# Attention and two MLPs: early values per head in column halves, and a new order of GpSimd's and VectorE's early work

## What was changed

The values of an early pair were one matmul for each half of the keys: both heads' values as 128 stationary columns, both heads' probabilities as 256 moving columns, of which two quarters of the result were used. Now each head has a matmul of its own with 64 stationary columns and 128 moving ones, which writes its 64 rows of the same 128 PSUM columns. ScalarE's copy of x is one instruction of 128 rows, and its semaphore counts one for each pair. On GpSimd the split of pair s-5's x comes ahead of the scaling of pair s, and the split of the second weight block comes after the early pairs. On VectorE the two tests of the far distances come ahead of the branch, and the rest of the far distances one pair earlier.

```diff
--- before.py
+++ after.py
@@ -394,7 +394,7 @@
                         load_values(i + 1)
             with sp.Else():
                 sp.wait_ge(iota_done, 8)
-                sp.wait_ge(setup, NEAR_DONE)
+                sp.wait_ge(setup, NEAR_DONE + 2)
                 load_weights_out(0, 0)
                 load_weights_out(0, 1)
                 for f in range(2, NF):
@@ -513,7 +513,7 @@
 
                 i, hp = divmod(j, KD)
                 hi = xT_hi[:, hp, i * P:(i + 1) * P]
-                pool.wait_ge(x_copied, 2 * j + 2)
+                pool.wait_ge(x_copied, j + 1)
                 pool.tensor_scalar(hi, x_all[:, j % 2], 1.0, 1.0, ALU.mult, ALU.mult).then_inc(early_x_hi, 1)
                 pool.wait_ge(early_x_hi, j + 1)
                 pool.tensor_tensor(xT_lo[:, hp, i * P:(i + 1) * P], x_all[:, j % 2], hi.bitcast(F32), ALU.subtract
@@ -544,15 +544,16 @@
                 for hp in range(KD):
                     make_first_tables(hp)
                 for s in range(AHEAD):
-                    scale_p(s)
-                    if s in (2, 4):
-                        high_w_in(s // 2 - 1)
-                    if s in (3, 5):
-                        low_w_in(s // 2 - 1)
                     if s >= 5:
                         split_early_x(s - 5)
+                    scale_p(s)
+                    if s == 2:
+                        high_w_in(0)
+                    if s == 3:
+                        low_w_in(0)
                 for j in range(AHEAD - 5, AHEAD - 3):
                     split_early_x(j)
+                split_w_in(1)
                 step(1, True)
                 for j in range(AHEAD - 3, AHEAD):
                     split_early_x(j)
@@ -596,7 +597,7 @@
                 pe.wait_ge(k_lo_done, key_parts(j))
                 pe.wait_ge(q_lo_done, j - AHEAD + 1)
                 if j == AHEAD:
-                    pe.wait_ge(x_copied, 2 * (AHEAD - 1))
+                    pe.wait_ge(x_copied, AHEAD - 1)
                 else:
                     pe.wait_ge(max_done, 2 * j)
                 for h in range(2):
@@ -613,7 +614,7 @@
                 if 2 <= j < AHEAD - 2:
                     pe.wait_ge(pt_copied, j - 1)
                 elif j == AHEAD:
-                    pe.wait_ge(x_copied, 2 * AHEAD)
+                    pe.wait_ge(x_copied, AHEAD)
                 elif j > AHEAD:
                     pe.wait_ge(x_lo_done, 2 * (j - AHEAD))
                 dst = ps[:, p_bank(j)]
@@ -629,12 +630,13 @@
                 pe.wait_ge(v_in_s[i % 2], 16 * fills(i)[1])
                 pe.wait_ge(pt_copied, j + 1)
                 if j >= 2:
-                    pe.wait_ge(x_copied, 2 * (j - 1))
-                dst = ps[:, o_bank(j), 0:2 * P]
+                    pe.wait_ge(x_copied, j - 1)
                 for half in halves(j):
-                    mm = pe.matmul(dst, v_in[:, i % 2, half, hp * P:(hp + 1) * P],
-                                   pt_all[:, j % 2, 2 * half * P:2 * (half + 1) * P],
-                                   start=half == halves(j)[0], stop=half == halves(j)[-1])
+                    for h in range(2):
+                        r, c = slice(h * D, (h + 1) * D), slice((2 * half + h) * P, (2 * half + h + 1) * P)
+                        mm = pe.matmul(ps[r, o_bank(j), 0:P],
+                                       v_in[:, i % 2, half, hp * P + h * D:hp * P + (h + 1) * D], pt_all[:, j % 2, c],
+                                       start=half == halves(j)[0], stop=half == halves(j)[-1])
                 mm.then_inc(o_ready, 1)
 
             def weighted_values(j):
@@ -857,10 +859,7 @@
                 act.wait_ge(o_ready, j + 1)
                 if j >= 2:
                     act.wait_ge(early_x_done, j - 1)
-                for h in range(2):
-                    r = slice(h * D, (h + 1) * D)
-                    act.activation(x_all[r, j % 2], ps[r, o_bank(j), h * P:(h + 1) * P], ACT.Copy
-                                   ).then_inc(x_copied, 1)
+                act.activation(x_all[:, j % 2], ps[:, o_bank(j), 0:P], ACT.Copy).then_inc(x_copied, 1)
 
             def split_x(j):
                 i, hp = divmod(j, KD)
@@ -1255,13 +1254,17 @@
             dve.scalar_tensor_tensor(flag[:], count[:, 0:1], float(NGLOB), flag_test[:, 1:2],
                                      ALU.is_le, ALU.mult).then_inc(flag_done, 1)
 
-            def distances_within(c):
+            def distances_tests(c):
 
                 rel, key = tmp[0].bitcast(I32)[:, c], tmp[1].bitcast(I32)[:, c]
-                within, beyond, others = tmp[2][:, c], tmp[3][:, c], tmp[4][:, c]
+                beyond, others = tmp[3][:, c], tmp[4][:, c]
                 dve.tensor_scalar(beyond, rel, count[:, 1:2], BIG, ALU.is_ge, ALU.mult).then_inc(setup, 1)
                 dve.tensor_scalar(others, key, count[:, 0:1], BIG, ALU.is_ge, ALU.mult).then_inc(setup, 1)
                 chain[0] += 2
+
+            def distances_within(c):
+
+                rel, (within, beyond, others) = tmp[0].bitcast(I32)[:, c], (x[:, c] for x in tmp[2:5])
                 dve.wait_ge(setup, chain[0])
                 link(dve.tensor_tensor(beyond, rel, beyond, ALU.max))
                 dve.scalar_tensor_tensor(within, others, count[:, 1:2], beyond, ALU.max, ALU.min).then_inc(setup, 1)
@@ -1269,7 +1272,9 @@
 
             dve.wait_ge(iota_done, 8)
             assert chain[0] == COUNTS_DONE
+            distances_tests(slice(0, P))
             distances_within(slice(0, P))
+            distances_tests(slice(P, 3 * P))
             dve.wait_ge(flag_done, 1)
             fast = dve.value_load(flag[0:1, 0:1], min_val=0, max_val=1)
             at_branch = chain[0]
@@ -1277,11 +1282,11 @@
                 for s in range(AHEAD + 3):
                     if s < AHEAD:
                         negated_scores(s)
+                    if s == 1:
+                        distances_within(slice(P, 3 * P))
+                        assert chain[0] == DISTANCES_DONE
                     if 0 <= s - 1 < AHEAD:
                         inverse_sums(s - 1)
-                    if s == 2:
-                        distances_within(slice(P, 3 * P))
-                        assert chain[0] == DISTANCES_DONE
                     if 0 <= s - 3:
                         copy_early_p(s - 3)
                 for n in range(OVER):
```

## The computation

```
scores = q @ k.T / sqrt(64) - slope[h] * dist         # 2 batches, 8 heads, 768 tokens, 64 per head
a      = softmax(scores where local (96 back) or global (first 8), else -1e9)
x      = (a @ v), heads side by side                  # 1536 x 512
g      = max(0.01 * h, h),  h = x @ w_in              # 512 x 2048
x      = g @ w_out                                    # 2048 x 512
h      = x @ w_in2;  g = P(h) / (Q(h) + 1e-6)         # P cubic, Q with |h| and h*h
out    = g @ w_out2                                   # 1536 x 512, f32
```

## The kernel as it stood

| | |
|---|---|
| median of three runs | 633.26 us |
| the profiled execution's own time | 633.39 us |
| its span | 631.6 us |
| TensorE matmul busy (PE) | 614.9 us, 97% |
| VectorE (DVE) | 440.3 us, 70% |
| ScalarE (ACT) | 363.0 us, 57% |
| GpSimd (POOL) | 464.4 us, 74% |
| chain that ended last, PE lines 692 and 722 | 41% and 40% |
| the same chain, line 820, 510, 862, 635, 519 | 1% each |

### Profiler output for the unedited kernel

How to read it: one execution, slowest core, us unless ns; L and a number is a source line. 1 busy time by engine, 2 the same in 40 slices (tenths; PEclk the granted TensorE clock), 3 DMA queues, 4 the chain that set the end, 5 groups by cost and what they waited for, 6 DMA issues and landing times.

```text
span 631.6 us, 9409 instructions
## 1 busy us (share of the span) xinstructions
PE 614.9 (97%) x2900; PEld 502.5 (80%) x2900; DVE 440.3 (70%) x968; ACT 363.0 (57%) x808; POOL 464.4 (74%) x601
## 2 busy tenths in 40 slices
PE   5999899999999999999999999999999999999997
PEld 3567788888878888888888888888888888888885
DVE  5773676677787677633222289888888888888885
ACT  5673465465565565532212277766676666876664
POOL 5777877887878878877766677676776667766672
PEclk9999899999999999999999999999999999999999
DMA  9465246531211211013322310000010000100001
GB/s 229 142 174 157 72 119 179 166 105 46 68 52 50 69 46 38 2 37 90 105 84 93 97 33 2 0 1 1 1 67 0 2 0 2 66 2 1 1 2 66
DMA packets 63319, 38.95 MB, mean 62 GB/s; under 512 B 8480, under 2 KB 57632, under 8 KB 63264
## 3 DMA queue, kind: packets, MB, share of 16 engines
q1 hardware_dynamic: 61664, 37.51, 20.4%
q10 hardware_dynamic: 1600, 0.79, 0.5%
HBM read 34.08 MB, written 3.15 MB: 59 GB/s over the span
## 4 chain that ended last, share of the span: by engine, by line
PE 89%; DVE 3%; POOL 3%; ACT 3%; issue 1%; DMA 0%; DVEq 0%; ACTq 0%
PE ps L692 41%; PE ps L722 40%; PE ps L623 2%; PE ps L607 2%; ACT arena L820 1%; POOL arena L510 1%; PE ps L650 1%; PE ps L649 1%; PE ps L648 1%; ACT arena L862 1%; PE ps L635 1%; POOL xT_lo L519 1%; DMA counts<-in_sizes_dram 0%; PE ps L590 0%; DVE arena L1088 0%
## 5 line engine op out<-in xcount | busy, mean ns | idle before, releaser
L692 PE MATMUL ps<-xT_hi,wi_lo 128*128 128x512 f32 x384 | 152.4, 397 | 0.0
L692 PE MATMUL ps<-xT_lo,wi_hi 128*128 128x512 f32 x384 | 150.2, 391 | 0.0
L692 PE MATMUL ps<-xT_hi,wi_hi 128*128 128x512 f32 x384 | 149.8, 390 | 0.2 <-POOL xT_lo L519 0.2
L484 POOL TENSOR_TENSOR wi_lo<-w_raw,wi_hi 128x512 fp32r<-128x512 f32 x96 | 124.3, 1295 | 7.8
L496 POOL TENSOR_TENSOR wo_lo<-w_raw,wo_hi 128x512 fp32r<-128x512 f32 x94 | 122.5, 1303 | 7.8
L479 POOL TENSOR_SCALAR wi_hi<-w_raw 128x512 fp32r<-128x512 f32 x96 | 59.8, 623 | 48.5 <-PE ps L692 46.8
L494 POOL TENSOR_SCALAR wo_hi<-w_raw 128x512 fp32r<-128x512 f32 x94 | 59.5, 632 | 45.2 <-PE ps L722 45.2
L1156 DVE TENSOR_TENSOR g_lo<-ps,g_hi 128x512 fp32r<-128x512 f32 x93 | 63.9, 687 | 32.9 <-ACT g_hi L924 32.6
L924 ACT ACTIVATE g_hi<-ps 128x512 fp32r<-128x512 f32 x93 | 56.0, 602 | 52.9 <-DVE ps L1148 46.8
L692 PEld LDWEIGHTS ps<-xT_hi,wi_hi 128*128 128x128 f32 x384 | 72.2, 188 | 14.8 <-issue 0.5
L692 PEld LDWEIGHTS ps<-xT_lo,wi_hi 128*128 128x128 f32 x384 | 72.1, 188 | 13.9
(11 more groups left out here) (93 smaller groups left out, 1160.5 us busy)
## 6 DMA issues: line engine op xcount, KB each, us to landing
w_raw<-in_moe_w_in_dram SPq DMA_DIRECT2D x32, 256.0 KB, 2.9
w_raw<-in_moe_w_out_dram SPq DMA_DIRECT2D x32, 256.0 KB, 3.2
arena<-in_k_dram SPq DMA_DIRECT2D x59, 64.0 KB, 2.3
arena<-in_q_dram SPq DMA_DIRECT2D x56, 64.0 KB, 2.3
arena<-in_v_dram SPq DMA_DIRECT2D x12, 256.0 KB, 3.4
out_dram<-arena SPq DMA_DIRECT2D x12, 256.0 KB, 2.2
arena<-in_v_dram SPq DMA_DIRECT2D x10, 192.0 KB, 3.1
arena<-in_k_dram SPq DMA_DIRECT2D x3, 448.0 KB, 5.2
```

The costliest lines, as they stand in the source:

```text
L484: pool.tensor_tensor(wi_lo[:, n % 2], w_raw[:, n % NF, 0:512], wi_hi[:, n % 2].bitcast(F32), ALU.subtract).then_inc(wi_lo_done, 1)
L692: mm = pe.matmul(dst, ws[:, n % 2, w], xs[:, kd, tok], start=i == 0, stop=i == 3 * KD - 1)
```

## Forecast, written ahead of the run

The first 52 us were taken to be bound by a ScalarE and GpSimd loop beside a nearly full TensorE; savings of 3.3, 0.7 and 0.4 us sum to about 4.4, giving 629.0 us, range 626.4 to 632.4.

## Measured

The edit hardly moved the run time (-0.36%).

The changed kernel takes 630.13 us (median of 7 runs, 629.07 to 633.91), the kernel before 632.43 us beside it (631.67 to 633.61): a ratio of 0.9964, 95% interval 0.9949 to 0.9979.

A forecast was written before the change was run, and what follows sets the result against it.

The forecast's parts named there:

- The values shrink, because the two halves of the array overlap: Early pairs' values on TensorE: each head moves 128 columns into its own array half; 0.95 us becomes 0.5 to 0.6.
- The other outcome: Early values: halves that do not overlap cost 1.15 us instead of 0.95; time 635 us; slower was given 0.06.
- TensorE then needs 1.7 us a pair, and VectorE holds the pace at 1.88: Early pairs: TensorE needs about 1.7 us, VectorE with its gaps sets some 1.88 us a pair instead of 2.09.
- Splitting x ahead of the scaling frees the loop through ScalarE and GpSimd: Early pairs: the split of x leaves the loop of copy, exponentials, scaling and split; then TensorE limits unless the values shrink.
- 0.2 us in each of 16 pairs gives 3.3 us: Early stage: the faster pace saves 0.2 us in each of 16 pairs, 3.3 us of the 4.4 us sum.
- the second weight block had left their way: Start of the early stage: its 1.23 us leave the chain; with the far distances only 0.7 us counted, TensorE being almost full.
- Slower loads would leave only 1 to 2 us: Loads in the early stage: if they cannot come faster at 191 GB/s, 1 to 2 us of gain remain; no separate chance.
- The far distances leave the chain and save half a microsecond: Start of the early stage: about half a microsecond of them leaves the chain, counted within 0.7 us with the second weight block.
- The end of the stage saves 0.4 us: End of the early stage: the last values inside the first product save 0.4 us.
- the 4.4 us forecast: Whole kernel: about 4.4 us saved, from 3.3 for the pace, 0.7 at the start and 0.4 at the end.

## Looking back

### Why the direction was right and where the other 2 us went

**Main cause.** The change made the kernel 2.3 us faster because a pair at the full clock takes TensorE 1.81 us instead of 2.09, and because the end of the early stage is 2.0 us shorter, 1.6 of them with the new order alone. It made it no faster than that because, with column-half matmuls in the first pairs, TensorE stays at 1.2 GHz until 24 to 27 us, where the kernel before is at 2.4 GHz by 19 us. With the old form put back for the first 8 of the 20 early pairs alone (one wide value matmul for each half of the keys, and two copies of x), the clock was up by 16 us and the kernel took 626.70 us (ratio to the kernel before 0.9903, 0.9889 to 0.9917) against 630.21 us for the whole change (0.9961, 0.9951 to 0.9971): 3.5 us. The slowest of its four executions (627.21 us) is faster than the fastest of the 17 of the whole change (628.74). The other way round, column halves in those 8 pairs alone cost 1.5 us (629.97 against 628.47 us with wide values throughout). At the lower clock itself the halves are no slower: transposes and values of a first pair take 1.24 us with them and 1.47 wide. It is the clock that is late. In five traces with halves in the first pairs, the scores first last 0.70 us instead of 1.23 at 21, 23, 24, 26 and 27 us; in three with wide values at 15, 16 and 19 us.

In what follows the new order alone is the whole change with the values and the copies of x left in their old form, and the new values alone are the kernel before with the new matmuls and the one copy. Pairs are counted from 0.

**Step by step.**

- *The values shrink, because the two halves of the array overlap.* Right. They hold TensorE for 0.59 us instead of 0.95; 0.5 to 0.6 had been forecast. The other outcome, halves that run one after the other and a time of 635 us, did not come. The Trainium skill (TensorEngine Tiling (Array Packing), Key Properties) says that different tiles can load weights and multiply in parallel, and the trace agrees: eight instructions take 0.59 us where four with as many columns in all took 0.95.
- *TensorE then needs 1.7 us a pair, and VectorE holds the pace at 1.88.* Wrong in what holds the pace. It was a little better, 1.81 us, and TensorE itself holds it: 0.63 for scores, 0.59 for transposes, 0.59 for values. VectorE kept up. TensorE needs 1.81 and not 1.7 because the transposes went from 0.50 to 0.59 us; of the 0.36 us that the values gave, 0.28 are left.
- *Splitting x ahead of the scaling frees the loop through ScalarE and GpSimd, and both parts are needed.* Right for the pace: with the new order alone it stayed at 2.08 us a pair, with the new values alone it came to 1.89, with both to 1.81.
- *0.2 us in each of 16 pairs gives 3.3 us.* Here the forecast failed. The gain of 0.28 us comes only in pairs at the full clock and not waiting for data: 5 + 3 of them in the execution of 628.2 us. These stretches are 2.6 us shorter, 2.2 by the pace and 0.3 because one of the pairs of the kernel before took 2.43 us instead of 2.09. The forecast treated the TensorE clock as the same before and after. In that execution the pairs up to pair 10 were no sooner than before (26.45 against 26.09 us), though the second weight block had left their way, for which and for the far distances 0.7 us had been counted.
- *Slower loads would leave only 1 to 2 us.* This was named beside the sum and came in part. The scores of tile 4 wait 1.85 us for their keys, where the kernel before did not wait. With the fourth weight block loaded later the wait was 0.91 us, the kernel 628.22 us, and at the old pace, with the new order alone, there was no wait. In the first of seven executions the clock also fell behind the wait (granted 0.59 in 40 to 44 us), and that one took 633.9 us; its mean granted clock is 0.997, that of the other six 0.999 or 1.000.
- *The far distances leave the chain and save half a microsecond.* They saved nothing. They moved ahead of the inverse of the first pairs' sums, and the first transposes start at 10.38 to 10.55 us in the six traces with the new order, against 9.83 and 9.94 with the old one: 0.6 us later. With the new order alone this is made up by the scores of pair 5 (13.69 us, against 13.78 in the kernel before); the whole change has these scores at 13.39 and 13.56 us, the new values alone at 13.26.
- *The end of the stage saves 0.4 us.* Too small, by 1.6 us. From the last early scores to the first product there were 6.48 us before and 4.46 after. The kernel before waits there for a copy of x, for VectorE and for GpSimd (0.39, 0.70 and 0.16 us), all three in or beside the loop that the new order opens; the new order alone gives 4.90, so most of the gain is the order's. That the total came out at half of the forecast and not near nothing is in part luck: this excess hides as much of what the clock and the keys took.

**The account**, starts in us, the kernel before against the changed kernel in its execution with the span of 628.2:

| | before | after | change of the stretch |
|---|---|---|---|
| scores of pair 10 | 26.09 | 26.45 | +0.36 |
| scores of pair 15 | 36.52 | 35.48 | -1.40 |
| scores of pair 16 (keys of tile 4) | 38.61 | 39.21 | +1.64 |
| scores of pair 19 | 45.20 | 44.63 | -1.17 |
| first product | 51.68 | 49.09 | -2.02 |
| scores of pair 20, in the MLP | 69.64 | 66.39 | -0.66 |
| end of the span | 631.6 | 628.2 | -0.15 |

Two rows of it, of the kernel before and of the changed kernel:

```profile
51.68 0.47 PE L692 MATMUL ps<-xT_hi,wi_hi 128*128 128x512 f32 x1 [0.16 <-POOL xT_lo L519]
...
49.09 0.50 PE L694 MATMUL ps<-xT_hi,wi_hi 128*128 128x512 f32 x1
```

The sum is -3.4 us for these two executions, where the medians differ by 2.4. The difference lies in the profiled execution of the kernel before, whose clock fell in the first MLP (stretch, its length, TensorE's busy time, granted clock, DMA share, GB/s):

```profile
68.00:76.00 8.00, 6.36 (x25) 0.79 0.20 49
```

From the scores of pair 20 to those of pair 21 it takes 8.82 us there, and 7.73 in the changed kernel at a granted clock of 1.00. Without these 1.1 us the two spans would differ by an estimated 2.3. The last row of the table hides this, as the changed kernel lost about as much again behind it, 0.2 us up to ScalarE's last copy of the result and 0.7 from there to the end of the span. The new order without the halves gives 4.1 us by itself, so the 4.4 us forecast was near that of another kernel than the one that was made: with the halves only from the ninth pair on, it is 5.8 us (626.70 against 632.54).

**What is open.** Each kernel was traced in one execution, the whole change in two. The rise of the clock falls in two groups that do not overlap, but they are only 2 us apart (19.04 and 21.17 us), and within the groups it varies by 4 and 6 us. So the traces alone would not settle it; that the form used in the first pairs moves the time is shown by the runs. Which part of the form does it was not tried: the 64 columns of the matmuls, their shorter work in each pair, or the one copy of x in place of two. Why the median with the fourth weight block loaded later fell by 2.0 us, where its trace gives 1.3 to 1.4, is open as well: its six executions range from 625.07 to 630.35 us, so one with halves in the first pairs was faster than any with the wide form there, and it was not traced.

### What to carry to other kernels

In the first microseconds of a kernel a faster form of a matmul can cost more than it gains, by a later rise of the clock. Read from the durations of like matmuls when the clock rises, and try the old form up to there: here the wide form in the first 8 pairs and the faster one behind them was worth 3.5 us of 630. And a pair that takes 13% less time meets the next limit, so look at what the loads had in hand: the keys here came in time at 2.09 us a pair and late at 1.89 and at 1.81.

### What the runs showed of the hardware that was not expected

- TensorE has no idle row from 10.38 us on in the first trace of the changed kernel, and the scores still took 1.16 us at 24.27 us, before they took 0.64 at 27.34 us. The Trainium skill (TensorE: Matmul & The Clock Gate, Part 1: The HAM clock gate (the "warmup" mystery)) says that the default state is throttled, and activity releases the throttle. The trace agrees: the matmuls start slow, and the level rises once, between 24.27 and 27.34 us.
- The granted clock reads 1.00 in the windows of the first 30 us in all eight traces, though like matmuls last 1.23 us in part of them and 0.70 us in the rest. In the start of this kernel the durations show the level, and that column does not.
- The same wait of 1.85 us was followed by the lower clock in one execution and not in the other; after 1.48 us it fell in a third, with the new values alone (0.74 granted in 40 to 44 us). In the kernel before it fell behind an idle time of 1.87 us in the first MLP (0.79 granted in 68 to 76 us), and with the new order alone it did not, behind one of 1.81 us at the same place.
